# First loads on two queues, idle transposes ahead of them, and a double buffer for the unscaled attention output

### What is the reference?

```python
def _attn_ref(q, k, v):                      # q, k, v: (4, 8, 576, 64), float32
    scores = (1 / sqrt(64)) * q @ k.transpose(0, 1, 3, 2)
    scores = where(pos_q // 64 >= pos_k // 64, scores, -1e9)
    attn = exp(scores - max(scores, -1))
    attn = attn / (sum(attn, -1) + 1e-09)
    return attn @ v

def _moe_ref(x, w_in, w_out):                # 512 -> 2048 -> 512
    h = x @ w_in
    sp = where(h > 20.0, h, log1p(exp(minimum(h, 20.0))))
    return (h * tanh(sp)) @ w_out

def _moe2_ref(x, w_gate, w_val, w_out, rms_g):   # 512 -> 1536 -> 512
    xn = x / sqrt(mean(x * x, -1) + 1e-06) * rms_g
    g = xn @ w_gate
    return (g / (1 + exp(-g)) * (xn @ w_val)) @ w_out
```

### What does the change do?

Four things change. The first pair's keys are issued from ScalarE's queue and its queries from SyncE's, both without the wait `raw_clear` for the clearing of the padding rows, and the small load of `gvec` moves behind the first weight loads. TensorE starts with 16 transposes of the identity, whose results nobody reads, as soon as the identity is built. `x_sum` gets two buffers. The last 64 columns get two buffers of their own, `x_end`, stored by a transfer of their own, so that each pair is stored in two transfers. `meanf` and `maskf` lie in `prob3` now.

```diff
+WARM = 16
@@
-        xT = sb("xT", [P, S], at=attn)
-        x_sum = sb("x_sum", [P, 512], at=attn)
+        xT = sb("xT", [P, 512], at=attn)
+        x_sum = [sb(f"x_sum{i}", [P, 512], at=attn) for i in range(2)]
+        x_end = [sb(f"x_end{i}", [P, BLK], at=attn) for i in range(2)]
@@
-        meanf = sb("meanf", [P, P], at=attn)
-        maskf = sb("maskf", [P, P + BLK], at=attn)
@@
+        meanf, maskf = prob3[:, 0, 0:P], prob3[:, 1, 0:P + BLK]
@@
+        def load_heads(eng, raw, src, g, signal):
+            heads = src.rearrange("(g h) s d -> g h s d", h=2)[g]
+            for p in range(2):
+                eng.dma_start(raw[g % 2][:, 0:4, p, :],
+                              heads[p, 0:512].rearrange("(t p) d -> p t d", p=P)).then_inc(signal[g % 2], 16)
+            eng.dma_start(raw[g % 2][0:64, 4], heads[:, 512:S].rearrange("h p d -> p h d"))\
+                .then_inc(signal[g % 2], 16)
@@ SyncE
-            sp.dma_start(gvec[:], rms_g.rearrange("(t p) -> p t", p=P), allow_slow_non_contiguous=True)\
-                .then_inc(gvec_in, 16)
@@
             def store_pair(g):
+                sp.wait_ge(x_last, g + 1)
+                sp.dma_start(x_dram[g, :, 512:S], x_end[g % 2][:]).then_inc(x_end_stored[g % 2], 16)
                 sp.wait_ge(xT_done, g + 1)
-                sp.wait_ge(x_last, g + 1)
-                sp.dma_start(x_dram[g], xT[:]).then_inc(x_stored, 16)
+                sp.dma_start(x_dram[g, :, 0:512], xT[:]).then_inc(x_stored, 16)
@@
-            sp.wait_ge(raw_clear, 1)
-            load_qk(0)
+            load_heads(sp, raw_q, q, 0, qk_in)
             load_qk(1)
             load_v(0)
             load_v(1)
             load_unit(0)
             load_unit(1)
+            sp.dma_start(gvec[:], rms_g.rearrange("(t p) -> p t", p=P), allow_slow_non_contiguous=True)\
+                .then_inc(gvec_in, 16)
@@ GpSimd
-                               pattern=[[-1, P]], channel_multiplier=1).then_inc(consts, 1)
+                               pattern=[[-1, P]], channel_multiplier=1).then_inc(ident_ready, 1)
@@
-                pool.tensor_tensor(xT[:, 0:512], x_sum[:], rinv_all[:], ALU.mult).then_inc(xT_done, 1)
+                pool.tensor_tensor(xT[:, 0:512], x_sum[g % 2][:], rinv_all[:], ALU.mult).then_inc(xT_done, 1)
@@ ScalarE
+            load_heads(act, raw_k, k, 0, qk_in)
             act.preload_act_table_set("natural_log_exp_and_others")
@@ VectorE
-            z.then_inc(raw_clear, 1)
@@
-                need(dve, xT_done, g)
-                dve.tensor_copy(x_sum[:], ps[:, PVB]).then_inc(x_summed, 1)
+                need(dve, xT_done, g - 1)
+                dve.tensor_copy(x_sum[g % 2][:], ps[:, PVB]).then_inc(x_summed, 1)
@@
-                need(dve, x_stored, 16 * g)
-                dve.tensor_copy(xT[:, 512:S], ps[:, ring(g + 1, PV4), 0:64]).then_inc(x_last, 1)
+                need(dve, x_end_stored[g % 2], 16 * (g // 2))
+                dve.tensor_copy(x_end[g % 2][:], ps[:, ring(g + 1, PV4), 0:64]).then_inc(x_last, 1)
@@ TensorE
-            pe.wait_ge(consts, 3)
+            pe.wait_ge(ident_ready, 1)
+            for _ in range(WARM):
+                pe.transpose(ps[:, PVB, 0:P], ident[:], ident[:])
+            pe.wait_ge(consts, 2)
```

More of the change, by code:

```diff
@@ L183, in build @@
         mask_ms = sem("mask_ms")
+        ident_ready = sem("ident_ready")
         consts = sem("consts")
@@ L187, in build @@
         v_in = [sem(f"v_in{i}") for i in range(2)]
-        raw_clear = sem("raw_clear")
         tail_ps = sem("tail_ps")
@@ L209, in build @@
         x_stored = sem("x_stored")
+        x_end_stored = [sem(f"x_end_stored{i}") for i in range(2)]
         w_staged = [sem(f"w_staged{i}") for i in range(3)]
@@ L269, in _ @@
         def _(sp):
-            sp.dma_start(gvec[:], rms_g.rearrange("(t p) -> p t", p=P), allow_slow_non_contiguous=True)\
-                .then_inc(gvec_in, 16)
[L273 to L279, removed]
             def load_qk(g):
                 need(sp, k_ps, g - 1)
-                load_heads(raw_q, q, g, qk_in)
-                load_heads(raw_k, k, g, qk_in)
+                load_heads(sp, raw_q, q, g, qk_in)
+                load_heads(sp, raw_k, k, g, qk_in)
             def load_v(g):
                 need(sp, pv_done, 4 * (g - 2) + 4)
-                load_heads(raw_v, v, g, v_in)
+                load_heads(sp, raw_v, v, g, v_in)
             def store_pair(g):
+                sp.wait_ge(x_last, g + 1)
+                sp.dma_start(x_dram[g, :, 512:S], x_end[g % 2][:]).then_inc(x_end_stored[g % 2], 16)
                 sp.wait_ge(xT_done, g + 1)
-                sp.wait_ge(x_last, g + 1)
-                sp.dma_start(x_dram[g], xT[:]).then_inc(x_stored, 16)
+                sp.dma_start(x_dram[g, :, 0:512], xT[:]).then_inc(x_stored, 16)
             def store_inverses(g):
@@ L349, in _ @@
                 if g == 7:
+                    for h in range(2):
+                        sp.wait_ge(x_end_stored[h], 16 * 2)
                     sp.wait_ge(x_stored, 16 * 4)
@@ L352, in _ @@
             store_pair(PAIRS - 1)
+            for h in range(2):
+                sp.wait_ge(x_end_stored[h], 16 * PAIRS // 2)
             sp.wait_ge(x_stored, 16 * PAIRS)
@@ L657, in _ @@
             z.then_inc(consts, 1)
-            dve.memset(meanf[:], 1.0 / D).then_inc(mask_ms, 1)
-            dve.memset(maskf[:], 0.0).then_inc(mask_ms, 1)
+            dve.memset(meanf, 1.0 / D).then_inc(mask_ms, 1)
+            dve.memset(maskf, 0.0).then_inc(mask_ms, 1)
             dve.wait_ge(mask_ms, 2)
@@ L663, in _ @@
                 dve.memset(maskf[64 * p:64 * p + 1, P:P + BLK], MASKED).then_inc(mask_ms, 1)
-            dve.tensor_copy(mean_w[:], meanf[:]).then_inc(x2_stored, 1)
+            dve.tensor_copy(mean_w[:], meanf).then_inc(x2_stored, 1)
             dve.wait_ge(mask_ms, 6)
-            dve.tensor_copy(mask[:], maskf[:]).then_inc(consts, 1)
+            dve.tensor_copy(mask[:], maskf).then_inc(consts, 1)
             for j in range(3):
```

### What did one profiled run look like?

The page is one execution under the profiler, slowest core; times in us unless marked ns, Lnnn a source line. Parts: engine busy times, 40 slices in busy tenths (PEclk is TensorE's granted clock), DMA queues, the critical chain, the costliest instruction groups (busy, mean ns, idle before and its releaser), DMA issues.

```text
span 1037.5 us, 17920 instructions
## 1 busy us (share of the span) xinstructions
PE 1000.6 (96%) x6724; PEld 918.3 (89%) x6724; DVE 662.6 (64%) x1275; ACT 438.4 (42%) x948; POOL 175.1 (17%) x149
## 2 busy tenths in 40 slices
PE   6999999989999999999998899999999999999997
PEld 4776666789999999999998799999999899999996
DVE  5888788889999998999999965522323224124111
ACT  3555454444454555545455544523224224214212
POOL 3455456300000000000300130111130031031000
PEclk9999999999999999999999999999999999999999
DMA  7556765211010000101011225120020020200101
GB/s 172 156 156 164 186 170 149 86 53 31 2 62 1 33 30 31 31 0 61 0 52 54 79 61 175 41 61 1 1 61 1 3 61 1 61 1 1 31 1 31
DMA packets 105279, 60.91 MB, mean 59 GB/s; under 512 B 60784, under 2 KB 95728, under 8 KB 105200
## 3 DMA queue, kind: packets, MB, share of 16 engines
q1 hardware_dynamic: 105200, 59.86, 20.4%
HBM read 45.62 MB, written 14.22 MB: 58 GB/s over the span
## 4 chain that ended last, share of the span: by engine, by line
PE 84%; DVE 8%; issue 3%; SPq 3%; DMA 1%; ACT 1%; ACTq 0%; DVEq 0%
PE ps L1041 26%; PE ps L1001 15%; PE ps L983 15%; PE ps L1059 13%; PE ps L954 3%; PE ps L941 3%; PE ps L947 3%; PE ps L929 1%; SPq L276 1%; DVE elementwise L785 1%; DVE elementwise L788 1%; DMA x_scratch<-xT 1%; DVE gHL L795 1%; PE ps L961 1%; DVE elementwise L782 1%
## 5 line engine op out<-in xcount | busy, mean ns | idle before, releaser
L983 PE MATMUL ps<-xHL,w_in_slots 128*128 128x384 f32 x1152 | 204.2, 327 | 2.3 <-DVE elementwise L791 1.6
L1001 PE MATMUL ps<-gHL,w_early 128*128 128x384 f32 x1008 | 180.9, 330 | 13.9 <-DVE gHL L795 13.8
L983 PEld LDWEIGHTS ps<-xHL,w_in_slots 128*128 128x128 f32 x1152 | 190.6, 190 | 3.0 <-issue 2.9
L1001 PEld LDWEIGHTS ps<-gHL,w_early 128*128 128x128 f32 x1008 | 167.5, 191 | 17.2 <-DVE gHL L795 13.2
L1041 PE MATMUL ps<-xHL,w_in_slots 128*128 128x384 f32 x864 | 151.5, 326 | 1.1 <-issue 1.1
L1041 PEld LDWEIGHTS ps<-xHL,w_in_slots 128*128 128x128 f32 x864 | 142.9, 189 | 3.3 <-issue 1.8
L876 DVE TENSOR_TENSOR ub<-ps,silu 128x384 f32<-128x384 f32 x72 | 40.1, 557 | 147.7 <-PE ps L1041 128.9
L626 ACT ACTIVATE uHL<-ub 128x384 fp32r<-128x384 f32 x72 | 37.7, 523 | 217.3 <-PE ps L1059 196.6
L879 DVE TENSOR_TENSOR uHL<-ub,uHL 128x384 fp32r<-128x384 f32 x72 | 51.2, 711 | 121.4 <-ACT uHL L626 121.4
L545 ACT ACTIVATE elementwise<-ps 128x384 f32<-128x384 f32 x96 | 47.1, 491 | 162.5 <-PE ps L983 146.7
L1041 PE MATMUL ps<-xHL,w_early 128*128 128x384 f32 x648 | 114.1, 326 | 0.0
(11 more groups left out here) (116 smaller groups left out, 1472.2 us busy)
## 6 DMA issues: line engine op xcount, KB each, us to landing
stage<-in_moe_w_out SPq DMA_DIRECT2D x28, 256.0 KB, 3.3
x_scratch<-xT SPq DMA_DIRECT2D x16, 288.0 KB, 3.4
xraw<-x_scratch SPq DMA_DIRECT2D x12, 384.0 KB, 4.1
x_scratch<-x2sb SPq DMA_DIRECT2D x6, 768.0 KB, 3.4
xraw<-x_scratch SPq DMA_DIRECT2D x6, 768.0 KB, 5.6
out_x<-osb SPq DMA_DIRECT2D x18, 256.0 KB, 3.0
raw_q<-in_q SPq DMA_DIRECT2D x32, 128.0 KB, 3.0
raw_k<-in_k SPq DMA_DIRECT2D x32, 128.0 KB, 2.5
```

Of the source, the lines that this page charges most:

```text
L983: mm = pe.matmul(ps[:, f % 4, 0:N], w[:, b, t], alternate(xHL[par][:, a, t]), start=n == 0, stop=n == 11, skip_group_check=True)
L1001: mm = pe.matmul(ps[:, 4 + t, 0:N], slot_of(f)[:, b, t * P:(t + 1) * P], alternate(gHL[f % 4][:, a]), start=f == 0 and n == 0, stop=f == F ...
```

### How long did it take before?

| what | value |
|---|---|
| time, median of 3 runs | 1040.47 us (1039.99 to 1040.73) |
| the profiled execution | 1039.37 us, its span 1037.5 us |
| TensorE matmul (PE) busy | 1000.6 us, 96% of the span |
| VectorE (DVE) busy | 662.6 us, 64% |
| ScalarE (ACT) busy | 438.4 us, 42% |
| GpSimd (POOL) busy | 175.1 us, 17% |
| chain that ended last, by engine | PE 84%, DVE 8%, issue 3%, SPq 3%, DMA 1% |

### What happened to the run time?

Faster: a run takes 0.57% less time than it did.

The changed kernel took 1034.82 us (median of 4 runs, 1033.03 to 1037.03), the kernel before 1040.43 us (4 runs, 1039.99 to 1040.73). The ratio is 0.9943, 95% interval 0.9923 to 0.9964: 5.6 us faster. The interval spans 3.7 to 8.0 us, so the total can't confirm terms of one or two microseconds. On another chip the same pair gave 0.9932 (0.9918 to 0.9946). The profiled execution of the changed kernel, at 1037.03 us and a span of 1035.2 us, was the slowest of its four, so the two traces differ by 2.3 us only.

What follows compares the result with a forecast made beforehand. TensorE was taken to bound the kernel almost everywhere, so its start and stalls count. Gains of 1.5 (landing), 1.7 (clock) and 2.3 us (store wait) sum to 5.5 us: 1040.5 to 1035.0 us, 8 in 10 between 1032.0 and 1037.8.

Steps and rivals of the forecast that it cites:

- The wait for the store: Attention part: two `x_end` buffers remove VectorE's 3.8 us wait for the previous pair's store and TensorE's resulting waits; gain 2.3 us.
- SyncE's queue, which is not on the path here: Attention part: the added store of each pair costs only SyncE's queue, taken to be off the path; no time charged.
- The earlier landing: Kernel start: without the 0.7 us wait and with two queues, loads land at 5.1 us, not 6.6 us; gain 1.5 us.
- The clock: First pair: idle transposes let part of TensorE's real first work run at the full clock; gain 1.7 us.
- The forecast's way to a slower kernel: 14 middle pairs: late values and inverse sums cost TensorE 0.5 us each, about 1042 us; slower by over 0.2%: 0.03.

### Why was the prediction right in its sum and wrong in one of its steps?

The change made the kernel 5.6 us faster, as the forecast of 5.5 us had it. The largest part that the runs show is the wait for the store of the pair of heads before, which the two buffers for the last 64 columns take away: it is worth 2.7 to 3.0 us. With the buffers alone the kernel took 0.9967 of the time before (0.9957 to 0.9977), 3.4 us less, and the attention part, from the first to the last product of the last columns with the values, took 180.6 us and not 183.4. With the start alone changed (two queues and idle transposes), the 3.6 us of waits for the store were back and that part took 183.5 us. That kernel was just as much faster, 0.9962 (0.9942 to 0.9981) or 4.0 us, but by two other things: an attention part that begins 1.2 us earlier, and 1.7 us in layer 2 that nobody had forecast. So about half of the gain is the buffers', and the forecast sum of 5.5 us was met in part by luck: one of its terms gave nothing, one gave half, and what stood in for them wasn't in it.

- **The wait for the store: right, a little small.** VectorE waited 3.8 us for it and TensorE for VectorE 1.9 us (matmuls) and 2.9 us (weight loads). It was forecast at 2.3 us; the traces give 2.7 us alone and 3.0 us in the changed kernel. The second store of each pair costs nothing that shows: no engine waits for it. "SyncE's queue, which is not on the path here" was wrong for the kernel before: three times its chain ran through SyncE's queue and the store behind it (3.4 us from issue to landing at 147.7 us), and SyncE was 3% of the chain. With the buffers alone it was 0%, with the start alone 2%. The second buffer of `x_sum`, which holds the first 512 columns, wasn't tried alone, but VectorE's copy into it waits for no store or GpSimd product before or after.
- **The earlier landing: right in kind, too large.** The step was that the last of the six loads would land at 5.1 us instead of 6.6 us, a gain of 1.5 us. The loads landed at 5.94 us and not 6.62, 0.7 us earlier. With two queues, the last load is issued 2.5 us sooner and takes 4.08 us instead of 2.22 us, with the DMA share at 1.0 to 1.3: the same bytes, and the second pair's queries behind them, fill the DMA engines. The run doesn't separate the two. The Trainium skill ("DMA: Bandwidth & Descriptors", Bandwidth) says that small descriptors each carry a fixed overhead; these loads move in rows of 256 bytes and reach 183 to 279 GB/s with a share over 1, which fits, but no run here changes the length of the rows.
- **The clock: wrong.** The step that failed is "Part of the real first work should then run at the full clock", 1.7 us, to be had from 16 transposes of the identity ahead of the loads. The first query transposes took 0.85 us and the score products 1.87 us with the idle transposes as without, and without them the first product of the last columns started at 26.60 us instead of 26.58: worth 0.02 us. What was missed are the pauses: TensorE stood still for 0.84 us between the idle transposes and the real ones, and for 0.78 us while ScalarE copied the keys, and it ran at the lower level until near 14 us. With 22 idle transposes, which fill the first pause, and 4 more behind the key transposes, which cut the second to 0.39 us, the same score products took 0.95 us, and the attention part ran 0.8 us ahead. Whether the longer idle work or the shorter pauses did more, that run doesn't separate. That pauses count is seen from the times: in the changed kernel TensorE had been busy for about 6 us by 8.5 us and stayed slow until near 14 us, while behind the 22 transposes it had doubled its speed by 7.5 us, after about 6 us without a pause. The Trainium skill ("TensorE: Matmul & The Clock Gate", Part 1) says that the lower level is the default and activity releases it; the 0.21 us of a transpose at the start against 0.11 us later agree.
- **What stood in for it.** Two pauses of TensorE in layer 2, near 815 us, are gone, 0.43 and 0.66 us, and the stretch around them is 1.6 us shorter. The traces put them down to no other engine and have instruction transfers beside them: they are read as waits for instructions. Over the whole program 50 such transfers became 41. The idle transposes add 32 instructions ahead of everything else, and 32 semaphore increments in their place, with no work, did the same: 417.4 us for layer 2, where the two kernels with neither had 419.2 and 419.3 us. So the 1.7 us forecast from the clock came from where the code lies, by luck.
- **The rest of the start.** 0.5 us more had been won by the first product of the last columns at 26.6 us (1.24 us in all, with 0.7 from the landing). The idle transposes have no part in it, as the kernel without them has it too; in the chain, the wait for VectorE's normalisation in the second pair is gone. It is small and was not followed.
- **What stays open.** Layer 1 took, from the last copy of attention to its last evacuation, 401.9 us before and 405.4 us after, and between 401.3 and 404.0 us in the six other traces. Of the 3.5 us between the first two, 3.2 us are idle time of TensorE, in longer waits for VectorE's activations (17.0 us against 13.8 us); why they are longer isn't shown. The clock isn't the difference: it fell near 218 us in the changed kernel, for 1.7 us, but about as much near 500 us in the kernel before, and the matmuls of layer 1 were busy 386.0 us against 385.7 us. Near 218 us it fell in four of the seven traces that have the same two pauses there, of 1.6 and 2.25 us, and why in these isn't shown either. The kernel with the buffers alone was only 0.3 us ahead as a whole in its trace: its loads landed 0.2 us later, and its matmuls in layer 1 were busy 1.3 us longer. By the other terms (1.2, 3.0 and 1.7) the gain is 5.9 us, by the medians 5.6 us, within an interval of 3.7 to 8.0 us.

The forecast's way to a slower kernel, values and inverse sums landing late for the added transfers, didn't come about: in the attention part no wait of TensorE for either is listed. GpSimd's wait for the inverse sums grew from 52.6 to 54.0 us, off the path.

### What carries over to other kernels?

Where a copy into a buffer waits for the store of that buffer's last contents, look who waits for the copy: a small second buffer for the piece that is on the path (64 of 576 columns here) was worth 2.7 to 3.0 us, more than the 1.2 us of the earlier start. Where the wait ends at a store, follow the chain on into the queue that issued it. Idle work that was to lift TensorE's clock did nothing here while it ended before the real work; it helped once it ran on until then and filled a pause between the first pieces as well. Look at the duration of the first real matmuls. And when a change adds instructions ahead of a loop, compare the instruction transfers and the pauses put down to "issue" before giving its gain to what the instructions do: the same number of increments that do no work tells the two apart. Before a clock that fell in one trace is blamed for a difference, look for its falls in the other trace too.

### What did the runs show of the hardware that was not expected?

- Behind 3.7 us of idle transposes, with pauses of 0.84 and 0.78 us, the score products took 1.87 us, as with no idle work at all; behind 5.0 us of them, with the first pause filled and the second cut to 0.39 us, they took 0.95 us.
- The granted-clock column read 1.00 at the start, where transposes took 0.21 us, twice their later 0.11 us; in layer 1 it did fall, to 0.50, with matmul groups of 2.81 us instead of 1.95. Behind the same pauses of 1.6 and 2.25 us it fell in four traces and not in three.
- 32 instructions more at the head of TensorE's program saved 9 instruction transfers of 16 KB each (0.67 MB instead of 0.82 MB) and made a part that starts 610 us later 1.7 us shorter.
- With the last of six loads issued 2.5 us sooner, all six had landed only 0.7 us sooner.
